# Linear attention with two MLPs on one core: state sums from contiguous 32-column pieces, with next-tile loads and groups moved in the order

## The chip, the cores and the metric

The kernel runs on one core of a Trainium2 chip. The metric is device time in microseconds (us) of one execution, lower is better. Three runs of the kernel before gave 975.25, 977.49 and 978.25 us; the median is 977.49 us.

## The reference, cut to what matters

```python
def _attn_ref(q, k, v, alpha):                 # 4 batches, 8 heads, 768 tokens, 48 features
    state = zeros((B, H, D, D))
    for t in range(S):
        state = alpha[:, :, t, :, None] * state + einsum('bhd,bhe->bhde', k[:, :, t], v[:, :, t])
        y[:, :, t] = einsum('bhd,bhde->bhe', q[:, :, t], state)

def _moe_ref(x, w_in, w_out):                  # 3072 x 384, hidden 2048
    h = x @ w_in
    return (h - tanh(h)) @ w_out

def _moe2_ref(x, w_in, w_out, alpha):
    h = x @ w_in
    return (maximum(h, 0) + alpha * minimum(h, 0)) @ w_out

reference = _moe2_ref(_moe_ref(_attn_ref(q, k, v, alpha)))
```

All inputs and outputs are float32.

## The kernel before, in words

The 768 tokens of each of the 4 batches are cut into 6 tiles of 128 tokens (tile 0 to tile 5). The first MLP runs tile by tile, then the second MLP runs tile by tile. A pass of one tile through one MLP is 32 **slots** (the table LAYER): an "in" slot computes one block of 128 hidden features, an "out" slot adds one block to the 384 outputs. Float32 is kept by splitting each operand into a high and a low part (w_hi, w_lo, x_hi, x_lo, g_hi, g_lo), so a slot is nine matmuls of 512 columns (L818 and L868 in "in" slots, L877, L878 and L881 in "out" slots). Slot 0 and slot 1 are "in", then they alternate, "in" on even and "out" on odd slots, and the last two are "out".

The attention of tile 0 runs alone at the start. The attention of tile a (1 to 5) runs **beside** the first MLP's pass of tile a-1: `beside(a)` places its steps in slots by three tables, and every engine walks through the same slots in the same order, with its part of the MLP first and its attention steps behind it. Nothing is scheduled at run time: an engine waits at a step until the semaphores allow it, and all that stands behind on that engine waits too. The steps of one tile are, in order:

- six score **groups** e = 1, 3, 4, 5, 6, 7 at the slots E_SLOTS[a] (L640, L646 on TensorE), with the products of decay factors on GpSimd (`product`, `grow`), the query factors and masks on VectorE (`begin`, `grow`, `mask`) and copies on ScalarE;
- "turn" 0 and 1 in the two slots behind group 7: VectorE turns k in 32 x 32 blocks (`dve.transpose`, L1317) into k_turned, once for tokens 0 to 63 and once for tokens 64 to 127; sixteen DMAs on SP's queue (`move_k_turned`, L501, eight for each half) then carry it to kT, where tokens are partitions;
- "ST" at slot ST_AT[a] (`state_products`, L800): k times v summed over tokens, for tokens 0 to 63 of this tile and for tokens 64 to 127 of the tile before. Each matmul has 64 rows of tokens, 64 columns of features of one head of a pair as weights, and 48 columns of v (or a cut of them). The 64 features stand 16 elements apart in kT (`kT_later`);
- "add" and "scale" on VectorE (L1336, L1329) bring the sums into the state, "place" on ScalarE (L1050 to L1052) copies the state beside v;
- "Y" 0 and 1 (`outputs`, L734), the outputs of the first and of the last 64 tokens, at ST_AT[a] + Y_BEHIND_ST. Y(0) writes the banks that the sums came in, so it waits until "add" 0 has read them (`state_added[0]`). Y(1) is followed by `split`, which makes x_hi and x_lo for the next pass.

SP issues the loads of tile a+1 in `loads_beside(a)`, in the order written there, each behind the waits that free its buffer. Its first wait there is for the sums of the tile before.

The first pass also prepares the first MLP's low weights w_lo on VectorE, one block in each of the slots that W_LO_BESIDE names; the "in" slot of block f waits for it.

In the trace an fp32 matmul of the program stands as two, so the 68 of ST in tiles 2 to 5 are 136 rows, with 136 weight loads (LDWEIGHTS), and the 34 of ST in tile 1 are 68.

Of the kernel before, what the change touches and what calls it, by code (L numbers as in the profile page):

```python
# [8 lines left out]
TILES = S // C  # L9
# [5 lines left out]
LANES = 2  # L15
# [22 lines left out]
def g_hi_block(h):  # L38
# [10 lines left out]
E_SLOTS = {1: (3, 7, 13, 16, 18, 20), 2: (1, 5, 10, 13, 16, 18), 3: (1, 5, 10, 13, 16, 18),  # L49
           4: (1, 5, 10, 13, 16, 18), 5: (1, 5, 10, 13, 16, 18)}  # L50
ST_AT = {1: 25, 2: 23, 3: 23, 4: 23, 5: 23}
FIRST_ST = 2
Y_BEHIND_ST = (3, 5)
# [72 lines left out]
W_LO_BESIDE = {0: [3], 1: [7], 2: [8], 9: [9], 11: [10], 17: [11], 18: [12], 22: [13], 23: [14], 24: [15]}  # L126
# [81 lines left out]
def attention_mlp(nc, q, q_first, a_odd, k, v, alpha, w_in1, w_out1, w_in2, w_out2, alpha2, x1, out):  # L208
    with ExitStack() as ctx:
# [56 lines left out]
        kT_later = kT[:, :, :].rearrange("p (h half) (f x) -> p h (half f) x", half=2, x=X)  # L266
# [211 lines left out]
        def _(sp):  # L478
# [25 lines left out]
            def load_q(a):  # L504

                for hh in range(2):
                    sp.dma_start(q_w[64 * hh:64 * hh + D, :, hh, :],
                                 q[(2 * a + hh) * D:(2 * a + hh + 1) * D, :].rearrange("p (x t) -> p x t", x=X)
                                 ).then_inc(ld_q[LANES], 16)
                past(sp, q_begun[LANES], Q_BEGUN * (a - 1))  # L510
# [11 lines left out]
            def load_second_tile():  # L522
# [3 lines left out]
                load_q(1)  # L526
                sp.wait_ge(y_done, B)
# [11 lines left out]
            def loads_beside(a):  # L539

                sp.wait_ge(st_done, LANES + a - 1)
                sp.wait_ge(turned[0], 2 * a)
                move_k_turned(0)
                if a < TILES - 1:
# [3 lines left out]
                    sp.wait_ge(tree_made[LANES], LATER_TREE * a)  # L548
                    sp.wait_ge(left_copied[LANES], LEFT_COPIES * a)
                    sp.wait_ge(k_grown[LANES], K_GROWN * a)  # L550
                    load_alpha(a + 1)
                    sp.wait_ge(turned[1], 2 * a)
                    load_k(a + 1)
                sp.wait_ge(st_done, LANES + a)
                load_v(1, a)
                if a < TILES - 1:
                    move_k_turned(1)
                    sp.wait_ge(ld_kT[0], MOVES * 16 * a)
                    load_odd(a + 1)
                    sp.wait_ge(y_chunk, 2 * a - 1)  # L560
# [59 lines left out]
        def _(pe):  # L620
# [161 lines left out]
            def state_products(a):  # L782
# [7 lines left out]
                for step, pair in enumerate(zip(U_ORDER[0], U_ORDER[1])):  # L790
                    if step == U_SHARED and a > 1:
                        pe.wait_ge(first_sums, a - 1)
                    for chunk, x in enumerate(pair):
# [3 lines left out]
                        for bank, first, es in u_places(chunk, x):  # L797
                            for hh in range(2):
                                v_first = VP * x + D * hh
                                mm = pe.matmul(U_BANK[bank][64 * hh:64 * hh + 64, first:first + es.stop - es.start],  # L800
                                               kT_later[rows, hh, :, x],
# [327 lines left out]
        def _(dve):  # L1129
# [149 lines left out]
            def attention(work, a):  # L1279
                n = a - 1  # L1280
                for what, i in work:
# [29 lines left out]
                    if what == "turn":  # L1311
# [3 lines left out]
                        for part in range(2):  # L1315
                            xs = slice(XL * part, XL * part + XL)
                            dve.transpose(  # L1317
                                k_turned[:, 2 * i:2 * i + 2, :].rearrange("p n (f x) -> p x n f", x=X)[:, xs],
# [339 lines left out]
```

## Time and profile before

| | |
|---|---|
| median of three runs | 977.49 us |
| time of the profiled execution | 974.93 us |
| its span, first to last instruction | 973.2 us |
| TensorE (PE) busy | 918.7 us, 94% |
| VectorE (DVE) busy | 572.7 us, 59% |
| ScalarE (ACT) busy | 331.3 us, 34% |
| GpSimd (POOL) busy | 198.7 us, 20% |
| mean granted TensorE clock | 0.970 |
| HBM read and written | 46.15 MB, 9.44 MB |

PE is the busiest engine over the whole span. The span falls into tile 0's attention (to about 43 us), the five passes that have attention beside them (to 512.88 us), one pass of the first MLP alone, and six passes of the second MLP, which have nothing beside them. The change touches only the five passes with attention.

### The profile page before, as it was taken

Reading aid. Unit: us, or ns where it says so; the run is one execution under the profiler, and the core shown is the slowest. Engines: PE = TensorE matmul, PEld = TensorE weight load, DVE = VectorE, ACT = ScalarE, POOL = GpSimd, SP = SyncE. Lnnn points to the kernel's source line nnn. Section 1 sums busy time; section 2 is a strip of 40 time slices with the busy share of each in tenths; the row PEclk is TensorE's granted clock in tenths of the full one; section 3 lists DMA queues with packets and bytes.
Section 4 is the critical chain, followed back from the end, with each engine's and each line's share of the span. In section 5 each row is a group of like instructions: output and inputs, shape, how many; then the busy total and the mean of one; then the engine's idle time right before and its main releaser. Section 6 shows DMA issues by size and latency. Waiting matters only on the chain.

```text
span 973.2 us, 22699 instructions
## 1 busy us (share of the span) xinstructions
PE 918.7 (94%) x9855; PEld 753.4 (77%) x9855; DVE 572.7 (59%) x749; ACT 331.3 (34%) x551; POOL 198.7 (20%) x179
## 2 busy tenths in 40 slices
PE   4799899969996999799999999999999999999998
PEld 3688687857785878687788888888888888888887
DVE  7988638832983298339743445555555555555553
ACT  6843443434243424342444451121121211211212
POOL 7763214402440234023402450000000000000000
PEclk9799999989998899899999999999999999999999
DMA  8640550081009100910008100010010010100000
GB/s 283 173 155 3 144 140 2 3 225 58 3 8 238 40 2 11 239 37 3 23 25 286 40 33 33 1 65 0 0 65 0 26 39 0 65 0 0 33 1 33
DMA packets 25429, 61.58 MB, mean 63 GB/s; under 512 B 3424, under 2 KB 11616, under 8 KB 22816
## 3 DMA queue, kind: packets, MB, share of 16 engines
q1 hardware_dynamic: 25136, 59.59, 20.5%
q8 instruction: 69, 1.13, 0.5%
q10 hardware_dynamic: 208, 0.72, 0.2%
q14 instruction: 16, 0.13, 0.0%
HBM read 46.15 MB, written 9.44 MB: 57 GB/s over the span
## 4 chain that ended last, share of the span: by engine, by line
PE 52%; DVE 1%; SPq 0%; issue 0%; DMA 0%; ACT 0%; DVEq 0%
PE ph L868 17%; PE acc L877 9%; PE ph L818 9%; PE acc L881 8%; PE acc L878 8%; SPq L501 0%; PE ps L646 0%; PE ps L734 0%; DVE prob L1184 0%; PE ps L800 0%; DVE q_w L1165 0%; DMA kT<-trees 0%; DVE trees L1317 0%; PE py L800 0%; DVE q_w L1175 0%
## 5 line engine op out<-in xcount | busy, mean ns | idle before, releaser
L1106 ACT ACTIVATE g_hi<-g 128x512 fp32r<-128x512 f32 x192 | 121.2, 631 | 449.1 <-PE acc L881 326.0
L1387 DVE TENSOR_TENSOR g_lo<-g,g_hi 128x512 fp32r<-128x512 f32 x192 | 147.7, 770 | 211.8 <-ACT g_hi L1106 211.3
L878 PE MATMUL acc<-g_hi,w_hi 128*128 128x512 f32 x576 | 226.0, 392 | 6.8 <-issue 6.8
L877 PE MATMUL acc<-g_hi,w_lo 128*128 128x512 f32 x576 | 228.7, 397 | 0.0
L868 PE MATMUL ph<-x_hi,w_hi 128*128 128x512 f32 x576 | 228.3, 396 | 0.0
L868 PE MATMUL ph<-x_lo,w_hi 128*128 128x512 f32 x576 | 227.6, 395 | 0.0
L881 PE MATMUL acc<-g_lo,w_hi 128*128 128x512 f32 x576 | 225.5, 392 | 0.0
L818 PE MATMUL ph<-x_hi,w_lo 128*128 128x512 f32 (+1 forms) x579 | 168.8, 401 | 10.8 <-issue 4.4
L818 PEld LDWEIGHTS ph<-x_hi,w_lo 128*128 128x128 f32 x579 | 108.1, 191 | 35.7 <-issue 8.9
L878 PEld LDWEIGHTS acc<-g_hi,w_hi 128*128 128x128 f32 x576 | 109.1, 189 | 29.1 <-issue 7.1
L868 PEld LDWEIGHTS ph<-x_hi,w_hi 128*128 128x128 f32 x576 | 110.4, 192 | 23.9
L868 PEld LDWEIGHTS ph<-x_lo,w_hi 128*128 128x128 f32 x576 | 110.5, 192 | 23.6
L877 PEld LDWEIGHTS acc<-g_hi,w_lo 128*128 128x128 f32 x576 | 109.2, 190 | 24.3 <-issue 0.2
L881 PEld LDWEIGHTS acc<-g_lo,w_hi 128*128 128x128 f32 x576 | 109.1, 189 | 23.3
L1373 DVE TENSOR_TENSOR g<-ph,g 128x512 f32<-128x512 f32 x96 | 66.0, 687 | 77.7 <-ACT g L1087 77.2
L1379 DVE TENSOR_SCALAR g<-ph,slope 128x512 f32<-128x512 f32 x96 | 72.0, 750 | 58.2 <-PE ph L868 58.2
L1087 ACT ACTIVATE g<-ph 128x512 f32<-128x512 f32 x96 | 57.1, 594 | 94.1 <-PE ph L868 93.7
L1382 DVE SCALAR_TENSOR_TENSOR g<-ph,g 128x512 f32<-128x512 f32 x96 | 66.4, 692 | 3.3
L1468 POOL TENSOR_TENSOR k_t<-k_t,trees 128x512 f32<-128x512 f32 x42 | 49.5, 1194 | 89.2 <-PE ps L646 86.7
L1175 DVE TENSOR_TENSOR q_w<-q_w,py 64x1024 f32<-64x1024 f32 (+1 forms) x46 | 52.8, 1149 | 1.6 <-PE ps L640 0.4
L646 PEld LDWEIGHTS ps<-q_w,k_t 128*32 128x32 f32 x3456 | 37.7, 112 | 20.1 <-issue 18.2
L646 PE MATMUL ps<-q_w,k_t 128*32 128x32 f32 (+1 forms) x3456 | 41.4, 206 | 10.3 <-DVE q_w L1175 4.1
(153 smaller groups left out, 660.9 us busy)
## 6 DMA issues: line engine op xcount, KB each, us to landing
a_t<-alpha SPq DMA_DIRECT2D x5, 1024.0 KB, 10.4
k_t<-k SPq DMA_DIRECT2D x5, 1024.0 KB, 14.7
v_s<-v SPq DMA_DIRECT2D x10, 512.0 KB, 8.7
kT<-trees SPq DMA_DIRECT2D x72, 64.0 KB, 2.0
x<-x_out SPq DMA_DIRECT2D x6, 768.0 KB, 3.6
trees<-x SPq DMA_DIRECT2D x6, 768.0 KB, 5.2
q_w<-q SPq DMA_DIRECT2D x10, 384.0 KB, 5.6
out<-prob SPq DMA_DIRECT2D x5, 768.0 KB, 3.8
```

The lines of the kernel that those rows point to most:

```text
L646: mm = pe.matmul(at[t, width * i0:width * i0 + width], k_t[:, x * C + t.start:x * C + t.stop], moving(x, t), start=True, stop=True)
L818: pe.matmul(ph[:, f % 2, cols], w_lo[:, f, kt * 128:(kt + 1) * 128], x_hi[:, kt, cols], start=(kt == 0 and cols.start == 0), stop=False)
L868: mm = pe.matmul(ph[:, f % 2, :], w_hi[:, f, kt * 128:(kt + 1) * 128], x[:, kt, :], start=False, stop=(x is x_lo and kt == KT - 1))
L877: pe.matmul(acc[:, m, :], w_lo[:, f, part], g_hi[:, f % 2, :], start=(f == 0), stop=False)
L878: pe.matmul(acc[:, m, :], w_hi[:, f, part], g_hi[:, f % 2, :], start=False, stop=False)
L881: mm = pe.matmul(acc[:, m, :], w_hi[:, f, part], g_lo[:, f % 2, :], start=False, stop=(f == NF - 1))
L1087: act.activation(g[:, f % 2, :], ph[:, f % 2, :], ACT.Tanh).then_inc(g_part, 1)
L1106: act.activation(g_hi[:, f % 2, :], g[:, f % 2, :], ACT.Copy).then_inc(g_hi_made, 1)
L1373: dve.tensor_tensor(g[:, f % 2, :], ph[:, f % 2, :], g[:, f % 2, :], ALU.subtract).then_inc(g_made, 1)
L1379: dve.tensor_scalar(g[:, f % 2, :], ph[:, f % 2, :], 0.0, slope[:, f:f + 1], ALU.min, ALU.mult).then_inc(g_part, 1)
L1382: dve.scalar_tensor_tensor(out=g[:, f % 2, :], in0=ph[:, f % 2, :], scalar=0.0, in1=g[:, f % 2, :], op0=ALU.max, op1=ALU.add).then_inc(g_m ...
L1387: dve.tensor_tensor(g_lo[:, f % 2, :], g[:, f % 2, :], g_hi[:, f % 2, :].bitcast(F32), ALU.subtract).then_inc(g_lo_made, 1)
```

## The change

Five edits go together.

1. The layout of kT (and of k_turned, which becomes it) is now pair by pair: the 32 features of one piece stand beside each other, where they stood 16 elements apart. VectorE's turns write 32 contiguous elements for a block. ST reads its weights in contiguous pieces of 32 columns, and so has four matmuls of 32 columns for a pair of heads where it had two of 64.
2. The groups of tiles 2 to 5 stand two slots later (3, 7, 12, 15, 18, 20 for 1, 5, 10, 13, 16, 18), their ST two slots later (25 for 23), and Y(0) and Y(1) two and four slots behind ST for three and five. In tile 1 the last two groups and ST stand one slot later.
3. SP's order changes: the loads of the query pairs and of alpha for tile a+1 come first, as soon as tile a's group 3 has let go of their buffers; the load of k and the second eight moves of kT come behind Y(1) of tile a.
4. GpSimd's first product of a tile no longer waits for the moves of kT; its second does.
5. w_lo of block 13 is made in slot 20 for slot 22; blocks 14 and 15 in slots 24 and 25 for 23 and 24.

```diff
-E_SLOTS = {1: (3, 7, 13, 16, 18, 20), 2: (1, 5, 10, 13, 16, 18), 3: (1, 5, 10, 13, 16, 18),
-           4: (1, 5, 10, 13, 16, 18), 5: (1, 5, 10, 13, 16, 18)}
-ST_AT = {1: 25, 2: 23, 3: 23, 4: 23, 5: 23}
+E_SLOTS = {1: (3, 7, 13, 16, 19, 21), 2: (3, 7, 12, 15, 18, 20), 3: (3, 7, 12, 15, 18, 20),
+           4: (3, 7, 12, 15, 18, 20), 5: (3, 7, 12, 15, 18, 20)}
+ST_AT = {1: 26, 2: 25, 3: 25, 4: 25, 5: 25}
 FIRST_ST = 2
-Y_BEHIND_ST = (3, 5)
+Y_BEHIND_ST = (2, 4)
...
-W_LO_BESIDE = {0: [3], 1: [7], 2: [8], 9: [9], 11: [10], 17: [11], 18: [12], 22: [13], 23: [14], 24: [15]}
+W_LO_BESIDE = {0: [3], 1: [7], 2: [8], 9: [9], 11: [10], 17: [11], 18: [12], 20: [13], 24: [14], 25: [15]}
...
             def loads_beside(a):
 
-                sp.wait_ge(st_done, LANES + a - 1)
+                n = a - 1
+                if a < TILES - 1:
+                    load_pairs(a + 1)
+                    sp.wait_ge(tree_made[LANES], LATER_TREE * n + 2)
+                    sp.wait_ge(k_grown[LANES], K_GROWN * n + 2 * K_PARTS)
+                    sp.wait_ge(left_copied[LANES], LEFT_COPIES * n + 1)
+                    load_alpha(a + 1)
+                sp.wait_ge(st_done, LANES + n)
                 sp.wait_ge(turned[0], 2 * a)
                 move_k_turned(0)
                 if a < TILES - 1:
                     sp.wait_ge(q_copied, Q_COPIED * a)
                     sp.wait_ge(q_last, Q_LAST * a)
                     load_q(a + 1)
-                    sp.wait_ge(tree_made[LANES], LATER_TREE * a)
-                    sp.wait_ge(left_copied[LANES], LEFT_COPIES * a)
-                    sp.wait_ge(k_grown[LANES], K_GROWN * a)
-                    load_alpha(a + 1)
-                    sp.wait_ge(turned[1], 2 * a)
-                    load_k(a + 1)
                 sp.wait_ge(st_done, LANES + a)
                 load_v(1, a)
                 if a < TILES - 1:
+                    sp.wait_ge(y_chunk, 2 * a)
+                    sp.wait_ge(turned[1], 2 * a)
                     move_k_turned(1)
+                    load_k(a + 1)
                     sp.wait_ge(ld_kT[0], MOVES * 16 * a)
                     load_odd(a + 1)
-                    sp.wait_ge(y_chunk, 2 * a - 1)
                     load_v(0, a + 1)
...
-                            for hh in range(2):
-                                v_first = VP * x + D * hh
-                                mm = pe.matmul(U_BANK[bank][64 * hh:64 * hh + 64, first:first + es.stop - es.start],
-                                               kT_later[rows, hh, :, x],
+                            for r in range(4):
+                                v_first = VP * x + D * (r // 2)
+                                mm = pe.matmul(U_BANK[bank][32 * r:32 * r + 32, first:first + es.stop - es.start],
+                                               kT[rows, r, 32 * x:32 * x + 32],
                                                v_s[chunk][rows, v_first + es.start:v_first + es.stop], start=True, stop=True)
...
-                                k_turned[:, 2 * i:2 * i + 2, :].rearrange("p n (f x) -> p x n f", x=X)[:, xs],
+                                k_turned[:, 2 * i:2 * i + 2, 32 * xs.start:32 * xs.stop].rearrange("p n (x f) -> p x n f", f=32),
...
-                            pool.wait_ge(ld_kT[0], MOVES * 16 * n)
-                            pool.wait_ge(ld_kT[1], MOVES * 16 * n)
                         product(None, 1)
...
+                    if l == 1:
+                        past(pool, ld_kT[0], MOVES * 16 * n)
+                        past(pool, ld_kT[1], MOVES * 16 * n)
```

SP's queue, the loads beside one of the tiles 2 to 4, before (kT<-trees x8 are the eight moves of a half of the turned k, q_w, q_pairs, a_t, k_t, trees<-a_odd and the last v_s are loads for the next tile, the first v_s is this tile's):

```order
L501 DMA kT<-trees 32x512 x8
L507 DMA q_w<-q 48x2048 x2
L511 DMA q_pairs<-q_first 128x1024
L514 DMA a_t<-alpha 128x2048
L517 DMA k_t<-k 128x2048
L495 DMA v_s<-v 64x2048
L501 DMA kT<-trees 32x512 x8
L520 DMA trees<-a_odd 128x1024
L495 DMA v_s<-v 64x2048
```

The same queue now:

```order
L512 DMA q_pairs<-q_first 128x1024
L515 DMA a_t<-alpha 128x2048
L500 DMA kT<-trees 32x512 x8
L506 DMA q_w<-q 48x2048 x2
L494 DMA v_s<-v 64x2048
L500 DMA kT<-trees 32x512 x8
L518 DMA k_t<-k 128x2048
L521 DMA trees<-a_odd 128x1024
L494 DMA v_s<-v 64x2048
```

Two loads went ahead of the first eight moves; k_t went from ahead of this tile's v_s to behind the second eight moves, which themselves now wait for Y(1).

PE, the end of the slot ahead of Y(0) (L734, L739 after) in a tile from 2 to 5, before: an "in" slot stands there, the third slot behind ST.

```order
L878 MATMUL acc<-g_hi,w_hi 128x512
L881 MATMUL acc<-g_lo,w_hi 128x512
L818 MATMUL ph<-x_hi,w_lo 128x512 x3
L868 MATMUL ph<-x_hi,w_hi 128x512
L868 MATMUL ph<-x_lo,w_hi 128x512
L868 MATMUL ph<-x_hi,w_hi 128x512
L868 MATMUL ph<-x_lo,w_hi 128x512
L868 MATMUL ph<-x_hi,w_hi 128x512
L868 MATMUL ph<-x_lo,w_hi 128x512
L734 MATMUL ps<-prob,v_s 32x64 x12
```

And now, where an "out" slot stands there, the second slot behind ST:

```order
L873 MATMUL ph<-x_lo,w_hi 128x512
L882 MATMUL acc<-g_hi,w_lo 128x512
L883 MATMUL acc<-g_hi,w_hi 128x512
L886 MATMUL acc<-g_lo,w_hi 128x512
L882 MATMUL acc<-g_hi,w_lo 128x512
L883 MATMUL acc<-g_hi,w_hi 128x512
L886 MATMUL acc<-g_lo,w_hi 128x512
L882 MATMUL acc<-g_hi,w_lo 128x512
L883 MATMUL acc<-g_hi,w_hi 128x512
L886 MATMUL acc<-g_lo,w_hi 128x512
L739 MATMUL ps<-prob,v_s 32x64 x12
```

Y(0) has one slot less between itself and ST.

## Rows read from the trace of the kernel before

**Rows 1.** Waits of PE over the span: us in total, times, longest.
```profile
PE py L800 <- DMA kT<-trees: 7.7, 4, 2.0
PE ps L734 <- issue: 7.1, 1, 7.1
PE acc L878 <- issue: 6.8, 1, 6.8
PE ph L818 <- issue: 4.4, 1, 4.4
PE ph L818 <- DVE w_lo L1351: 4.2, 1, 4.2
```

**Rows 2.** Windows: five passes beside attention of tiles 1 to 5, one alone.
```profile
core 0: us, PE busy (x) PEld busy (x) DVE busy (x) ACT busy (x) POOL busy (x), PEclk, DMA share, GB/s
42.93:138.49 95.56, 91.05 (x1401) 74.39 (x1400) 71.62 (x86) 43.40 (x72) 36.77 (x28) 0.96 0.42 119
138.49:234.53 96.04, 86.37 (x1386) 70.32 (x1384) 57.25 (x72) 35.92 (x61) 25.81 (x22) 0.95 0.27 73
234.53:331.59 97.06, 87.71 (x1386) 71.27 (x1385) 56.84 (x71) 35.81 (x61) 25.80 (x22) 0.93 0.27 72
331.59:425.84 94.25, 87.30 (x1386) 70.84 (x1384) 56.83 (x71) 35.83 (x61) 25.78 (x22) 0.95 0.28 75
425.84:512.88 87.04, 84.47 (x1386) 69.16 (x1384) 54.26 (x68) 35.82 (x61) 23.92 (x21) 0.98 0.08 23
512.88:578.32 65.44, 65.44 (x290) 54.21 (x289) 29.20 (x33) 32.72 (x50) 25.40 (x14) 1.00 0.35 121
```

**Rows 3.** Windows: tile 2's ST, tile 3's wait, tile 5's ST; wait to wait.
```profile
199.50:204.00 4.50, 4.12 (x136) 4.05 (x136) 0.00 (x0) 0.00 (x0) 0.00 (x0) 0.89 1.01 184
...
309.70:316.50 6.80, 0.03 (x1) 0.00 (x0) 1.08 (x2) 1.01 (x3) 0.00 (x0) 0.69 1.04 218
...
487.00:500.00 13.00, 12.85 (x271) 11.21 (x275) 4.46 (x11) 4.44 (x7) 0.00 (x0) 0.87 0.17 43
...
220.45:316.50 96.05, 86.71 (x1392) 70.50 (x1392) 56.84 (x71) 36.69 (x63) 25.52 (x22) 0.94 0.30 78
316.50:413.86 97.36, 90.41 (x1392) 73.36 (x1393) 57.52 (x72) 36.45 (x62) 25.84 (x23) 0.93 0.27 73
```

**Rows 4.** The page's list of DMA queues: packets, MB, share of 16 engines.
```profile
q8 instruction: 69, 1.13, 0.5%
```

**Rows 5.** Windows of one line: tile 1's ST, a group, Y: PE, PEld, PEclk.
```profile
116.10:120.20 4.10, 4.08 (x68) 4.01 (x68) 1.00 1.02 371
...
468.10:469.50 1.40, 1.30 (x128) 1.19 (x128) 1.00 0.00 0
...
498.40:500.50 2.10, 1.99 (x128) 1.82 (x128) 1.00 0.03 8
```

**Rows 6.** Groups by line: VectorE's turns, and a 128x512 operation with contiguous output.
```profile
L1317 DVE STREAM_TRANSPOSE trees<-k_t 128x512 f32<-128x512 f32 x18 | 17.8, 1064 | 0.2
...
L1373 DVE TENSOR_TENSOR g<-ph,g 128x512 f32<-128x512 f32 x96 | 66.0, 687 | 77.7 <-ACT g L1087 77.2
```

**Rows 7.** Timeline of SP beside tile 2: start, us, what.
```profile
193.43 4.96 SPq L501 DMA_DIRECT2D kT<-trees  x8
```

**Rows 8.** Tile 5, end of ST to Y(0): timeline, the chain's last row.
```profile
491.42 1.15 DVE L1336 TENSOR_TENSOR state<-ps,state 128x480 f32<-128x480 f32 x4 [6.61 <-PE ps L800]
...
492.61 0.84 ACT L1050 ACTIVATE v_s<-state 48x768 f32<-48x768 f32 x1 [6.70 <-DVE state L1336]
...
495.89 0.95 DVE L1329 TENSOR_TENSOR state<-state,whole 128x768 f32<-128x768 f32 x1
...
497.91 0.18 DVE L1336 TENSOR_TENSOR state<-py,state 128x32 f32<-128x32 f32 x1
...
498.55 1.93 PE ps L734 x128
```

**Rows 9.** The load of k, source view.
```profile
DMA to landing us min/median/max: 6.8/14.7/15.9
```

More of the change, by code:

```diff
@@ L265, in attention_mlp @@
         kT_first = kT[:, :, :].rearrange("p r c -> p (r c)").rearrange("p (b c) -> p b c", b=B)
-        kT_later = kT[:, :, :].rearrange("p (h half) (f x) -> p h (half f) x", half=2, x=X)
         state = sb("state", [128, X, D])
@@ L509, in load_q, with load_pairs @@
                                  ).then_inc(ld_q[LANES], 16)
+            def load_pairs(a):
                 past(sp, q_begun[LANES], Q_BEGUN * (a - 1))
@@ L526, in load_second_tile @@
                 load_q(1)
+                load_pairs(1)
                 sp.wait_ge(y_done, B)
```

## The prediction

> **What bounds the kernel now.** I read the waits of PE first, then windows by pass, then the timeline of the places where a wait ends. PE is busy nearly all the time, so only what PE does or waits for counts. Its waits that this change can reach are four kinds [rows 1]: 7.7 us for the moves of kT, in four waits of about 1.9 (tiles 2 to 5, just ahead of ST); three waits called "issue", 7.1, 6.8 and 4.4 us; and 4.2 us for a w_lo in tile 1. By pass [rows 2], those beside tiles 2, 3 and 4 take 96.04, 97.06 and 94.25 us, that beside tile 5, which loads no next tile, 87.04. The excess over tile 5 is 26.2 us: 18.3 are the three "issue" waits, 7.9 the lower granted clock (0.93 to 0.95 against 0.98) that comes with them. A pass alone takes 65.44 us, so a slot is 65.44 / 32 = 2.05 us.
>
> I take the "issue" waits as PE waiting for its own code. In tile 3's wait PE starts one matmul in 6.8 us while the DMA engines are full (share 1.04); in tile 5, at share 0.17, the same stretch has no such wait [rows 3]. From the first dry point to the second and from the second to the third PE runs 1392 matmuls both times [rows 3], so it runs dry at the same distance in its program. And the instruction queue brought 69 packets of 16 KB [rows 4], through the same DMA engines as the loads.
>
> **The change part by part.**
>
> *The loads (edit 3).* q, pairs, alpha, k, this tile's v, eight moves, odd alpha and the next v were queued between the start of ST and Y(1). Now only q (0.75 MB) and this tile's v are. At the 184 GB/s of tile 2's ST [rows 3] q is through in 4 us, and no queue is left when Y(0) needs code. The three "issue" waits go: -18.3, and the clock with them: -7.9. What comes next: pairs and alpha, 1.5 MB, now move between groups 3 and 4; PE may want code there. Bounds: 0 to 2 us in each of tiles 2 to 4; I take 0.5, +1.5.
>
> *ST (edit 1).* Now 136 matmuls over two halves of rows take 4.1 us [rows 3] and tile 1's 68 over one half take as long [rows 5]: 60 ns a matmul on one half, shared well between the halves. The tile's weights stand 64 bytes apart. A group's 128 matmuls with contiguous 32-column weights and 32 moving columns take 1.30 us, 10.2 ns each, and Y's 128, with 64 moving columns, 1.99 us, 15.5 ns [rows 5]; for 48 columns I take 12.5. Tile 1 now has 136 on one half: 1.7 us for 4.1, -2.4. Tiles 2 to 5 have 272 on two halves: 3.4 us if the halves share nothing, 1.7 if they share as today; I take 1.7, as today's ratio is nearest. But 272 matmuls and 272 weight loads are 544 instructions, twice today's in under half the time (3 ns each), and q's load fills the DMA engines beside them. In tile 2 to 4 I let PE wait until q is nearly through: ST 4.7 us, +0.5 each over now; in tile 5, without q, 2.9, -1.3. Sum -2.2. Ends: 1.7 everywhere (-12), and 8.4 (below).
>
> By the Trainium skill (TensorE: Matmul & The Clock Gate, "Wait — 56ns, not 53.3ns?") no two matmuls start closer than about 25 ns, however few columns they have; by it ST would take 6.8 us and the sum would come out near 964. The group row above shows 10 ns in this kernel, so I go by the row.
>
> *The turns (edit 1).* A turn takes 1064 ns and writes with the 64-byte step; a 128x512 operation of VectorE with contiguous output takes 687 [rows 6]. Two turns precede the first eight moves, two steps of 0.99; at 0.69 they gain 0.6 us, at no gain 0. The moves themselves take 4.96 us to issue [rows 7] and are unchanged; group 7 and ST keep their distance of five slots. So the wait ahead of ST falls from 1.9 to 1.3: -0.6 in tiles 2 to 5, -2.4.
>
> *Tile 1 (edits 2 and 5).* w_lo of block 13 comes two slots earlier on VectorE, ahead of the last masks and turns that held it: -4.2. The wait for kT then shows, which it hid: between 0 and 2.5 us; I take +2.0. Of the 3.8 us that tile 1 loses to the clock (0.96 over 95.56 us), I give back 1.0.
>
> *Y(0) one slot nearer to ST (edit 2).* This speaks against the change. In tile 5 the sums are there at 491.42; "add" 1 ends, ScalarE places from 492.61, VectorE scales from 495.89, the last piece of "add" 0 ends at 498.09, and Y(0) starts at 498.55, just behind it [rows 8]. That chain is 6.7 us behind ST, its order on VectorE and ScalarE is as before, and none of it gets shorter. Two slots are 4.1 us, so PE will wait 2.6 at Y(0), where three slots covered the chain. Behind it stand the rest of the pass. Today a lower clock between ST and Y(0) costs 1.7 us (0.87 over 13 us [rows 3]); that falls inside the new wait, but the wait may be followed by a stretch of low clock in turn. Net I take +2.0 in tiles 2 to 5, +8.0; ends 0.9 and 4.3 each. In tile 1 "add" 1 and its place are missing and ST is followed by an "out" slot: no wait.
>
> *k behind Y(1) (edit 3).* SP now waits for Y(1), issues eight moves in 5 us, then k. k landed 6.8 us behind its issue at best, with another megabyte ahead of it, and 14.7 in the median [rows 9]. Group 1 comes six slots, 12.3 us, behind Y(1) (five, 10.2, in the pass from tile 1 to tile 2). Without that megabyte (2.8 us at the 371 GB/s of tile 1's ST [rows 5]) 4.0 is the low end; I take 5.9, so k is there 11.0 us behind Y(1): 0, and +0.8 for tile 2. Odd alpha, next, is wanted only behind group 1, by GpSimd.
>
> *The rest at nothing.* Groups two slots later keep their distances, so their covers are the same; GpSimd's first product moves into time when it idles.
>
> **Sum.** -18.3 -7.9 +1.5 -2.2 -2.4 -4.2 +2.0 -1.0 +8.0 +0.8 = -23.7 us, from the profiled execution's 974.93: 951.2. That execution is 2.6 below the median of the runs (977.49), from which the sum gives 953.8. I forecast **952**.
>
> **Rivals.**
> - *The code is always there.* Nothing in tile 5 shows a wait for code at DMA share 0.17, so ST might never wait: 1.7 us in tiles 2 to 5 and nothing at group 4, -9.0 -1.2 -1.5: 940. Against: ST would use code faster than any stretch of today. The Trainium skill (Runtime: NRT & Kernel Launch, "Instruction fetch mechanics") says that code comes in blocks of 256 instructions while the block before runs, so that crossing a block is mostly hidden; the three waits of today contradict it under full DMA engines.
> - *Code is late again elsewhere.* The burst behind Y(1), or that at group 4, starves PE in tiles 2 to 4 by at least the smallest of today's waits, 4.4 for my 0.5: +11.7, 964. For: the bytes are the same. Against: the slots there use 18 instructions in 2 us.
> - *A matmul's price does not fall with its columns.* At today's 31 ns ST takes 8.4 us in tiles 2 to 5, and 4.1 in tile 1: +11.1 +5.5 +2.4, 971. Against: the group row. The rule of the Trainium skill that stands at ST above is a milder form of this rival.
> - *k is late: slower.* If k needs its median of 14.7 us, it lands 19.8 us behind Y(1): PE waits 7.5 us at group 1 of tiles 3 to 5 and 9.6 in tile 2, 984. It turns slower than before from a landing about 13 us behind the issue. For: moves, k, odd alpha and v share the queue. Against: the median was taken behind 2.3 MB of q, pairs and alpha, and only eight moves are ahead now.
>
> **How the numbers follow.** Forecast 0.52 (943 to 960), code always there 0.20, code late 0.13, price 0.07, k late 0.06, others 0.02. The range 937 to 967 takes in the first three with their bounds and leaves out the last ones and the tails, 0.2. A measurement of this kernel can tell about 0.3%, 2.9 us, from no change: faster 0.91, slower 0.06, the rest 0.03.
>
> **What would show it.** In the profile after: no "issue" wait of PE between ST and Y(1); the passes beside tiles 2 to 4 within 2 us of that beside tile 5; turns near 0.7 us; ST short in tile 1, and with a gap in its middle in tiles 2 to 4; PE waiting at Y(0) for VectorE's "add", four times 2 to 3 us; no wait for w_lo. I am wrong if Y(0) does not wait, if ST in tile 5 is longer than now, or if group 1 waits for k.

## The result, and the profile after

| | before | after |
|---|---|---|
| median of four runs each, side by side | 976.59 us | 964.56 us (961.22 to 969.18) |
| time of the profiled execution | 974.93 us | 961.22 us |
| its span | 973.2 us | 959.5 us |
| TensorE (PE) busy | 918.7 us | 905.5 us |
| VectorE busy | 572.7 us | 559.0 us |
| mean granted TensorE clock | 0.970 | 0.977 |

The ratio of the medians is 0.988, with a 95% interval of 0.983 to 0.993: faster by 12 us, where 952 and so some 25 us were forecast. The profiled execution after is the fastest of its four; the steps of the sum are judged against that one execution (961.22, where the sum gave 951.2).

The waits of PE after, to be held against [rows 1] (us in total, times, longest; L805 is ST, L739 is Y, L651 the groups, L823 an "in" slot):

```profile
PE ps L805 <- issue: 16.9, 4, 4.9
PE ps L739 <- DVE state L1341: 7.2, 4, 1.8
PE py L805 <- DMA kT<-trees: 5.0, 4, 1.3
PE ps L651 <- issue: 4.5, 4, 1.3
...
PE ph L823 <- DVE w_lo L1356: 2.5, 1, 2.5
```

The three "issue" waits of 18.3 us between ST and the slots behind Y are gone, and four others of 16.9 us stand in their place, all at one line: ST itself. The windows by pass (columns as in [rows 2]: stretch, length, busy time of PE, PEld, DVE, ACT, POOL, granted clock, DMA share, GB/s), for the five passes beside tiles 1 to 5:

```profile
43.42:133.26 89.84, 87.13 (x1469) 70.69 (x1468) 69.09 (x86) 43.48 (x72) 36.95 (x28) 0.98 0.36 99
133.26:226.06 92.80, 83.78 (x1521) 68.16 (x1520) 54.65 (x72) 35.88 (x61) 26.00 (x22) 0.98 0.28 77
226.06:318.24 92.18, 83.70 (x1521) 68.13 (x1520) 53.76 (x71) 35.93 (x61) 25.34 (x22) 0.98 0.28 77
318.24:410.13 91.89, 83.76 (x1522) 68.18 (x1520) 53.77 (x71) 35.92 (x61) 25.35 (x22) 0.98 0.27 77
410.13:499.18 89.05, 83.63 (x1522) 68.13 (x1521) 51.83 (x68) 35.92 (x61) 23.22 (x21) 0.98 0.17 49
```

The clock is back at 0.98 in all of them. Beside tile 5, which lost nothing to loads before, the pass became 2 us longer.

Windows of ST alone (L805; PE and PEld busy with the number of instructions, granted clock, DMA share, GB/s): tile 1, then tile 2 in three pieces, then tile 5 in three pieces.

```profile
116.70:118.40 1.70, 1.63 (x136) 1.49 (x136) 1.00 1.02 174
198.35:200.60 2.25, 2.04 (x200) 1.91 (x200) 1.00 0.98 193
200.60:205.30 4.70, 0.00 (x0) 0.00 (x0) 1.00 0.38 61
205.30:206.60 1.30, 1.18 (x72) 0.99 (x72) 0.50 0.06 13
474.25:476.40 2.15, 2.04 (x200) 1.91 (x200) 1.00 0.04 8
476.40:478.50 2.10, 0.00 (x0) 0.00 (x0) 0.97 0.00 0
478.50:479.80 1.30, 1.18 (x72) 0.99 (x72) 0.50 0.05 13
```

A matmul takes 10 to 12 ns, as forecast, and tile 1's 136 take 1.63 us for the 4.1 before. But in tiles 2 to 5 PE stops each time behind exactly 200 of 272 matmuls, and in the tiles shown it runs the other 72 at half the clock. ST takes 8.1 us in tile 2 for 4.2 before, and 5.4 in tile 5. In tile 5 no load moves (share 0.00), and PE still waits 2.2 us.

The same stretch of tile 2 in pieces of 1 us (same columns) shows when q's load ends:

```profile
201.40:202.40 1.00, 0.00 (x0) 0.00 (x0) 1.00 0.80 123
202.40:203.40 1.00, 0.00 (x0) 0.00 (x0) 1.00 0.12 16
...
204.40:205.40 1.00, 0.04 (x6) 0.04 (x9) 0.95 0.00 0
```

Nearly all of q is through at about 202.6 (its last packet ends at 203.2), and PE gets going at 205.36, 2.7 us after 202.6.

The smaller steps: the turns and the landing of k, each from its source view.

```profile
L1322 DVE STREAM_TRANSPOSE trees<-k_t x18: 668/670/712, 108.2 to 467.2; 128x512 f32<-128x512 f32 x18
```

```profile
DMA to landing us min/median/max: 5.0/5.3/6.9
```

A turn takes 670 ns for 1064 [rows 6], k lands in 5.3 us for 14.7 [rows 9]. The next two views are timelines of VectorE (start, us): in tile 2, where PE starts Y(0) at 213.69, and in tile 1, where PE waits for a w_lo until 112.89:

```profile
206.57 1.15 DVE L1341 TENSOR_TENSOR state<-ps,state 128x480 f32<-128x480 f32 x4 [9.51 <-PE ps L805]
...
211.13 0.95 DVE L1334 TENSOR_TENSOR state<-state,whole 128x768 f32<-128x768 f32 x1
...
213.15 0.18 DVE L1341 TENSOR_TENSOR state<-py,state 128x32 f32<-128x32 f32 x1
```

```profile
108.23 2.48 DVE L1322 STREAM_TRANSPOSE trees<-k_t 128x512 f32<-128x512 f32 x4
110.63 0.74 DVE L1392 TENSOR_TENSOR g_lo<-g,g_hi 128x512 fp32r<-128x512 f32 x1
111.29 0.68 DVE L1378 TENSOR_TENSOR g<-ph,g 128x512 f32<-128x512 f32 x1
111.89 0.94 DVE L1356 TENSOR_TENSOR w_lo<-w_raw,w_hi 128x768 fp32r<-128x768 f32 x1
```

The first shows the chain that holds Y(0) [rows 8]: add 1, scale at 211.13, and the end of add 0 at 213.33; "place" runs on ScalarE in between (207.76 to 209.78). The second shows the four operations of the two turns, then the w_lo of block 14, which PE wanted at 110.35.

### The profile page after: what moved, and what is told of

It is laid out like the page before. It is cut to its first block, busy times and chain, and to the rows that moved or that the text cites. A ratio compares the mean times of both kernels' runs of the same rounds, so it can differ in the third digit from the quotient of the medians.

```text
span 959.5 us, 23927 instructions
## 1 busy us (share of the span) xinstructions
PE 905.5 (94%) x10467; PEld 742.0 (77%) x10467; DVE 559.0 (58%) x749; ACT 331.5 (35%) x551; POOL 197.5 (21%) x179
## 4 chain that ended last, share of the span: by engine, by line
PE 87%; DVE 4%; issue 4%; SPq 2%; DMA 2%; ACT 1%; POOL 0%; DVEq 0%; POOLq 0%
PE ph L873 26%; PE ph L823 14%; PE acc L882 13%; PE acc L883 12%; PE acc L886 12%; PE ps L651 4%; SPq L500 2%; PE ps L739 2%; DVE prob L1189 1%; PE ps L805 1%; DMA kT<-trees 1%; DVE trees L1322 1%; DMA q_early<-q 1%; ACT g L1092 1%; PE py L805 1%
## 5 line engine op out<-in xcount | busy, mean ns | idle before, releaser
L1392 DVE TENSOR_TENSOR g_lo<-g,g_hi 128x512 fp32r<-128x512 f32 x192 | 143.9, 750 | 190.2 <-ACT g_hi L1111 189.9
L823 PE MATMUL ph<-x_hi,w_lo 128*128 128x512 f32 (+1 forms) x579 | 168.5, 400 | 2.7 <-DVE w_lo L1356 2.5
L823 PEld LDWEIGHTS ph<-x_hi,w_lo 128*128 128x128 f32 x579 | 107.8, 191 | 26.1 <-DVE w_lo L1356 3.0
L1092 ACT ACTIVATE g<-ph 128x512 f32<-128x512 f32 x96 | 57.1, 595 | 94.1 <-PE ph L873 93.6
L1473 POOL TENSOR_TENSOR k_t<-k_t,trees 128x512 f32<-128x512 f32 x42 | 46.9, 1131 | 93.2 <-PE ps L651 88.6
L651 PEld LDWEIGHTS ps<-q_w,k_t 128*32 128x32 f32 x3456 | 38.0, 113 | 17.6 <-issue 15.6
L651 PE MATMUL ps<-q_w,k_t 128*32 128x32 f32 (+1 forms) x3456 | 41.8, 207 | 7.9 <-issue 4.5
```

Of the source, the lines that this page charges most:

```text
L651: mm = pe.matmul(at[t, width * i0:width * i0 + width], k_t[:, x * C + t.start:x * C + t.stop], moving(x, t), start=True, stop=True)
L823: pe.matmul(ph[:, f % 2, cols], w_lo[:, f, kt * 128:(kt + 1) * 128], x_hi[:, kt, cols], start=(kt == 0 and cols.start == 0), stop=False)
L1092: act.activation(g[:, f % 2, :], ph[:, f % 2, :], ACT.Tanh).then_inc(g_part, 1)
L1392: dve.tensor_tensor(g_lo[:, f % 2, :], g[:, f % 2, :], g_hi[:, f % 2, :].bitcast(F32), ALU.subtract).then_inc(g_lo_made, 1)
```

## The experiments

The theory after this reading: ST's doubled code runs dry. ST has 544 instructions (272 matmuls and as many weight loads) for 3 us; PE has code for the first 400 of them, and the next piece comes 2 to 5 us late. Rivals: the stop is a wait for a load or a semaphore; or the shortfall lies in the wait at Y(0), in tile 1, or in the scatter between runs. All runs at a glance (start is where the first pass begins; then the passes beside tiles 1 to 5, from the profiled execution; the ratio is to the kernel before, run beside it; a0, e1, e2 and e3 ran side by side, so did e4, e5, e6 and e8, and so did e9, e10 and e11):

| run | median us | ratio, 95% interval | start | 1 | 2 | 3 | 4 | 5 |
|---|---|---|---|---|---|---|---|---|
| before | 976.6 | 1 | 42.9 | 95.6 | 96.0 | 97.1 | 94.3 | 87.0 |
| after | 964.6 | 0.988 (0.983 to 0.993) | 43.4 | 89.8 | 92.8 | 92.2 | 91.9 | 89.1 |
| a0 the change again | 965.6 | 0.989 (0.987 to 0.991) | 44.7 | 91.0 | 93.6 | 93.0 | 91.9 | 89.0 |
| e1 strided again | 965.2 | 0.989 (0.987 to 0.992) | 43.3 | 94.9 | 94.2 | 92.3 | 90.2 | 89.2 |
| e2 q behind ST | 955.7 | 0.980 (0.977 to 0.982) | 43.3 | 89.2 | 91.7 | 89.2 | 88.9 | 89.0 |
| e3 code shift | 987.1 | 1.011 (1.009 to 1.013) | 51.3 | 93.6 | 96.0 | 96.1 | 95.8 | 92.2 |
| e4 halves | 941.3 | 0.966 (0.963 to 0.969) | 43.6 | 89.9 | 88.1 | 85.9 | 85.7 | 85.9 |
| e5 Y later | 960.3 | 0.986 (0.982 to 0.989) | 44.0 | 90.4 | 91.9 | 92.1 | 91.5 | 87.2 |
| e6 loads alone | 961.8 | 0.986 (0.983 to 0.988) | 42.7 | 96.0 | 95.1 | 89.8 | 89.7 | 88.7 |
| e8 halves apart | 943.2 | 0.967 (0.965 to 0.970) | 43.3 | 94.4 | 83.4 | 86.6 | 85.3 | 86.0 |
| e9 apart, q ahead | 935.0 | 0.957 (0.955 to 0.959) | 45.1 | 92.5 | 83.6 | 86.1 | 84.4 | 83.3 |
| e10 apart, q behind | 942.5 | 0.966 (0.963 to 0.969) | 42.9 | 93.2 | 85.8 | 88.4 | 85.5 | 83.3 |
| e11 chain early | 937.3 | 0.960 (0.957 to 0.964) | 43.9 | 93.0 | 85.5 | 86.5 | 83.9 | 84.0 |

**The change again.** No edit.

> The changed kernel once more, unedited, as the yardstick of this set. Both theories: 961 to 969 us, the spread of its four runs, and the 'issue' waits of PE at the state sums (L805) again 4.9 us in each of tiles 2 to 4 and 2.2 us in tile 5, each behind 200 of the 272 matmuls. If the spread comes from the state sums, the waits there differ between this profile and the first by as much as the times do.

Measured: 965.6 us; the gap in ST again behind 200 matmuls, 4.5, 5.2, 4.9 and 2.2 us. The profiled span is 4.1 us longer than the first, and ST is no part of it: 1.3 of it lie in the start, 1.1 beside tile 1 and 1.7 beside tiles 2 and 3. What makes the runs of the change differ by 8 us was not found.

**Is it code? The shift.**

```diff
+                for _ in range(36):
+                    pe.matmul(acc[:, 1, 0:32], w_hi[:, 0, 0:128], w_hi[:, 0, 0:32], start=True, stop=True)
                 for _ in range(count):
                     pe.matmul(acc[:, 1, :], w_hi[:, 0, 0:128], w_hi[:, 0, 0:512], start=True, stop=True)
```

> 36 matmuls of 32 columns (36 weight loads with them, 72 instructions of PE in all) more at the start, where tile 0's attention leaves PE idle; nothing else changes, and no result depends on them. Theory (PE holds its code in blocks of 256 instructions, and ST runs over the end of the last block that is there): 72 more instructions ahead put ST 72 instructions further into a block, so the gap inside ST comes 36 matmuls earlier, behind 164 instead of 200, in all of tiles 2 to 5. The time stays within 3 us of the changed kernel. Rival (the gap is a wait for a load, a buffer or a semaphore of the program): it stays behind 200 matmuls.

Windows of ST in tile 2 and, last, the first piece in tile 5:

```profile
209.25:211.00 1.75, 1.72 (x164) 1.59 (x164) 1.00 0.87 192
211.00:216.00 5.00, 0.00 (x0) 0.00 (x0) 0.69 0.51 79
216.00:217.70 1.70, 1.59 (x108) 1.41 (x108) 0.50 0.05 10
496.50:498.30 1.80, 1.72 (x164) 1.59 (x164) 1.00 0.05 9
```

The stop comes behind 164 matmuls, in all four tiles. No wait that the program states has moved; only the place of the instructions in the code has. So the stop is PE's code, and the rival falls.

Counted from the start of the program, the stop has not moved at all. These windows reach from there to the stop in tile 2: before (where it stands in Y(0), behind 121 of its 128 matmuls), after, and in this run (busy time of PE and of PEld, each with its number of instructions, then the other engines):

```profile
0.00:213.41 213.41, 188.01 (x3507) 152.55 (x3507) 157.20 (x204) 105.87 (x185) 90.38 (x97) 0.94 0.42 124
0.00:200.45 200.45, 178.34 (x3509) 143.81 (x3509) 148.92 (x195) 102.04 (x179) 92.71 (x98) 0.92 0.42 123
0.00:211.00 211.00, 188.29 (x3509) 153.59 (x3509) 147.51 (x195) 102.19 (x179) 90.76 (x98) 0.98 0.39 116
```

Three programs stop behind the same 3507 to 3509 matmuls (and as many weight loads), at different work. So the code comes in blocks with fixed ends, and 400 instructions is where one ended in ST, not how many PE holds. The instruction queue brings 73 packets of 16 KB after (1.20 MB), for 69 before [rows 4]. In the pass beside tile 5 of the change it brings 12 (packets, MB, share):

```profile
q8 instruction: 12, 0.20, 0.9%
```

That is for 1522 matmuls and 1521 weight loads, 254 instructions a packet. The Trainium skill (Runtime: NRT & Kernel Launch, "Instruction fetch mechanics") speaks of blocks of 256 instructions, which agrees with the 254 counted here. It calls their crossing mostly hidden; ST in tile 5 shows 2.2 us with no load beside it, and the measurement decides.

The packets' own times show why PE waits. In tile 5 of the change one moves from 475.92 to 477.17 us, and PE goes on at 478.55. In tile 2 it moves only from 202.44, as q's load runs out, to 204.01, and PE goes on at 205.36. As an estimate from the count, PE enters its last block before the stop 254 instructions earlier, 73 matmuls into ST, at about 475.0 and 199.1. From there to going on it takes 3.6 us in tile 5 and 6.3 behind q's load, and ST uses a block up in 1.4 us.

The time was expected to stay within 3 us, and it rose by 21.5. The 36 matmuls themselves took 7.9 us (218 ns each, with 128-column weights) on the path of the start, which came 6.6 us later. The passes grew by 2.3 to 3.9 us each, 15.3 in sum, with five new "issue" waits in "in" slots (7.6 us), four of them just behind Y(0), and more low clock (47.8 us at half clock over the five passes, where the unedited change beside it has 13.7). The same program with its code 72 instructions further on loses 15 us in the passes. The new waits say that where the ends of the blocks fall against the dense pieces is part of this; how the 15 us divide between them and the clock was not measured.

**Does q's load make it longer?**

```diff
+                sp.wait_ge(st_done, LANES + a)
+                load_v(1, a)
                 if a < TILES - 1:
                     sp.wait_ge(q_copied, Q_COPIED * a)
                     sp.wait_ge(q_last, Q_LAST * a)
                     load_q(a + 1)
-                sp.wait_ge(st_done, LANES + a)
-                load_v(1, a)
```

> The load of q for the next tile (0.75 MB) is issued behind ST and behind this tile's v, not ahead of ST. Theory (code comes late through DMA engines that are full): the gap inside ST of tiles 2 to 4 falls from 4.9 us to the 2.2 us of tile 5, which has no q load: -2.7 x3 = -8 us against the changed kernel, and still behind 200 matmuls. Rival one (the load has no part in it): 4.9 us stay, no change. Rival two (the wait moves with the load): the 2.7 us appear between ST and Y(0) as an 'issue' wait there, where PE already waits 1.8 us for VectorE, so that the gain is 0 to 3 us.

Measured: 955.7 us, 9.9 less than the change beside it. ST in tile 2, in three windows:

```profile
198.20:200.30 2.10, 2.04 (x200) 1.90 (x200) 1.00 0.03 8
200.30:202.20 1.90, 0.00 (x0) 0.00 (x0) 1.00 0.00 0
202.20:203.20 1.00, 0.89 (x72) 0.76 (x72) 1.00 0.00 0
```

Without q the stop lasts 1.9 us instead of 4.9 (1.9 to 2.2 in the four tiles), still behind 200, and no "issue" wait came at Y(0), where the wait for VectorE came to 10.1 us in total (8.1 in the change beside it). The load makes the late code later, but is not what makes it late. Where the other 72 matmuls run at full clock, ST's matmuls take 2.04 + 0.89 = 2.9 us.

**Edit 1 undone.**

```diff
-                            for r in range(4):
-                                v_first = VP * x + D * (r // 2)
-                                mm = pe.matmul(U_BANK[bank][32 * r:32 * r + 32, first:first + es.stop - es.start],
-                                               kT[rows, r, 32 * x:32 * x + 32],
+                            for hh in range(2):
+                                v_first = VP * x + D * hh
+                                mm = pe.matmul(U_BANK[bank][64 * hh:64 * hh + 64, first:first + es.stop - es.start],
+                                               kT_later[rows, hh, :, x],
```

with the turns' old layout.

> Edit 1 undone, all else of the change kept: ST again has 64-column weights with the 64-byte step, 136 matmuls and 136 weight loads in tiles 2 to 5 for 272 and 272. Theory (the doubled code of ST runs out, and that costs more than the shorter matmuls give): no 'issue' wait inside ST, ST 4.2 us in each of tiles 2 to 5 (now 8.1 in tiles 2 to 4 and 5.4 in tile 5) and 4.1 in tile 1 (now 1.6), the wait for the moves of kT 1.9 for 1.24: -3.9 x3 -1.2 +2.5 +0.7 x4 = -7.6 us against the changed kernel, 957. Rival (the wait in ST is for something else, q's load or a semaphore, and does not depend on the number of instructions): the wait of 4.9 us stays, ST takes 4.2 + 4.9, and the kernel is 5 to 10 us slower than the changed one.

Measured: no stop in ST, 4.1 to 4.2 us in every tile, as the theory had it. But the time is that of the change (965.2 against 965.6), not 7.6 us less. Its waits (L740 is Y there, L824 and L874 the "in" slots) show why:

```profile
PE ps L740 <- issue: 3.7, 2, 1.9
PE ph L824 <- DVE w_lo L1357: 3.7, 1, 3.7
...
PE ph L874 <- issue: 2.1, 1, 2.1
...
PE ph L824 <- issue: 1.6, 1, 1.6
```

7.4 us of code waits stand at Y and beside it in tiles 2 to 4, and tile 1 loses its 3.9 us again. Half the code moved the stops, it did not end them. So the contiguous pieces give nothing by themselves in this order of loads: what ST saves it waits.

**The loads alone.** The kernel before with edits 3 and 4 and nothing else (their part of the change's diff).

> The kernel before with edits 3 and 4 alone (the new order of SP's loads, and GpSimd's wait for the moves at its second product): 64-column weights with the step, old slots, old w_lo. The prediction's step taken by itself: the three 'issue' waits (18.3 us) go and the low clock with them (7.9 us); group 1 stands three slots behind Y(1) in the pass from tile 1 to 2 and five in the others, so it waits for k about 5 us in tile 2 and 1 us in tiles 3 to 5: -26 + 8 = 958. Rival (a wait for code moves to where the next load is instead of going; with the step undone alone it showed as 4 us in tile 2 and 1.5 to 2 in tiles 3 and 4): 5 to 10 us of 'issue' waits stay, with their low clock: 965 to 970.

Measured: 961.8 us, 14.4 less than before: two of the five edits give about what all five do (the intervals of the ratios overlap). Windows beside tiles 2 to 4:

```profile
138.63:233.77 95.14, 87.46 (x1386) 71.34 (x1385) 56.90 (x72) 35.98 (x61) 25.48 (x22) 0.93 0.28 77
233.77:323.53 89.76, 85.01 (x1386) 69.27 (x1385) 56.04 (x71) 35.86 (x61) 25.26 (x22) 0.98 0.28 78
323.53:413.21 89.68, 85.44 (x1386) 69.81 (x1385) 56.08 (x71) 35.82 (x61) 25.32 (x22) 0.96 0.27 78
```

The pass beside tile 2 gains 0.9 us only: group 1, three slots behind Y(1), waits 4.2 us there, until 147.02, just behind the landing of k at 146.93, and Y waits 1.3 for code. The other two gain 7.3 and 4.6, to within 2 to 3 us of tile 5's 87.0. The step was right in kind, and its size lies between the theory's 958 and the rival's 965: "issue" waits of 0.8 to 1.3 us stay at other places. The later groups of edit 2 are what k needs.

**Y a slot later.**

```diff
-Y_BEHIND_ST = (2, 4)
+Y_BEHIND_ST = (3, 5)
```

> Y(0) and Y(1) three and five slots behind ST, as before the change, all else of the change kept. Theory (Y(0) waits because two slots are shorter than the chain of add, place and scale): PE's four waits of 1.8 us for VectorE's add go, -7.2; Y(1), and with it the moves, k and odd alpha, come one slot later, so group 1 of the next tile waits for k by up to 1 us in tiles 3 to 5 and 3 us in tile 2 (now 1.0 to 1.5 there): +2 to +5. The gap in ST stays. 958 to 963 against 965.6. Rival (the wait at Y(0) hides a wait for code, which shows when the first goes): an 'issue' wait of 1 to 2 us at Y(0) takes its place, no gain, or a loss with k's delay.

Measured: 960.3 us, 5.3 less than a0, which did not run beside it; by the ratios it is 3 us less, and their intervals overlap. In the profile, the waits at Y(0) are gone in tiles 2 to 4 and 0.7 in tile 5; group 1 waits 0.3 to 0.8 us. The stop in ST stays, 5.5, 5.4, 4.5 and 2.1 us. So the distance made a wait of its own, with no wait for code hidden behind it.

**ST in two halves.** The sums over the tile before (tokens 64 to 127) go one slot ahead, with add 1 behind them, which waits for that half alone; the second half waits for add 1 before it writes the bank that both share. The code is the same 272 matmuls.

```diff
-    slots[st].append(("ST", 0))
     if a > 1:
-        slots[st].append(("add", 1))
+        slots[st - 1] += [("ST", 1), ("add", 1)]
+    slots[st].append(("ST", 0))
...
+                    if chunk == 0 and x == X - 1 and a > 1:
+                        pe.wait_ge(state_added[1], len(U_ADDS[1]) * (a - 1))
```

> ST of tiles 2 to 5 in two halves: the sums over the previous tile's tokens 64 to 127, which need none of this tile's moves, in slot 24 with VectorE's add 1 behind them, and those over this tile's tokens 0 to 63 in slot 25 as before. The instructions are the same 272 matmuls and 272 weight loads, with the nine matmuls of a slot between the halves. Theory (ST uses its code faster than it is brought; the time between the halves lets the next block land): the 'issue' wait in ST falls from 4.9 us in tiles 2 to 4 and 2.2 in tile 5 to 0 to 2 us each; the two halves take 1.63 us each as tile 1's do, 3.3 together for 2.8 to 3.2 of matmuls now; Y(0) no longer waits for VectorE (now 1.8 us), since add 1 and the first place are done before ST ends. Sum -9 to -17, -7, +1 against the changed kernel at 965.6: 943 to 951. Rival (the same code comes through the same full DMA engines, so PE waits for it as long, only elsewhere): only the wait at Y(0) goes, 958 or more, with 'issue' waits of 13 us or more in total at the second half or at Y.

Measured: 941.3 us, below the range that was given, and 24 less than a0 by the medians, 22 by the ratios. No "issue" wait is left in ST. Windows beside tiles 2 to 5:

```profile
133.50:221.64 88.14, 83.24 (x1522) 67.42 (x1521) 57.73 (x72) 35.85 (x61) 26.55 (x22) 1.00 0.29 81
221.64:307.50 85.86, 82.86 (x1521) 67.54 (x1520) 53.79 (x71) 35.96 (x61) 25.38 (x22) 1.00 0.31 83
...
393.24:479.11 85.87, 82.78 (x1522) 67.54 (x1520) 51.93 (x68) 35.93 (x61) 23.23 (x21) 1.00 0.18 51
```

PE has as many matmuls as after, the granted clock is 1.00, and the stops are gone, with q's load ahead of ST as in the change. The block still ends inside a dense piece: by the count of instructions, 64 matmuls into the second half. But the slot of nine matmuls between the halves now lies between that end and the one before it, so 3.9 to 4.5 us pass from one to the other. In tile 5 that is enough by itself. In tiles 2 to 4 something else helps: the packet now moves ahead of most of q's load (in tile 2 from 199.24 to 200.28 us, with q issued at 199.49 and 200.52). What was expected of Y(0) was wrong: its wait stayed at 1.8 us, since scale still stood a slot behind ST. The wait for kT, of which nothing was said, fell to 0.6 us or less in tiles 2 to 5: the first half runs while the moves land.

**Towards a better version.** The halves at slots 24 and 26, the first place and scale between them, Y at 27 and 29:

```diff
     if a > 1:
-        slots[st - 1] += [("ST", 1), ("add", 1)]
-    slots[st].append(("ST", 0))
...
+        slots[st - 2] += [("ST", 1), ("add", 1)]
+    slots[st - 2].append(("place", 0))
+    slots[st - 1].append(("scale", 0))
+    slots[st] += [("ST", 0), ("add", 0)]
+    slots[st + 1].append(("place", 1))
```

The first of these runs (e8) also has q behind ST and w_lo of block 14 in slot 21.

> What the theories give if all of them hold: the halves of ST at slots 24 and 26 in tiles 2 to 5, with add 1, the first place and the scale between them, Y(0) and Y(1) at slots 27 and 29 in every tile, q's load behind ST as in the run that moved it alone, and w_lo of block 14 made in slot 21 for 24. Theory: no wait in ST beyond 1 us, none for the moves of kT (now 1.24, a slot more of time), none at Y(0) (the chain behind the second half is add 0 alone, 1.3 us beside an out slot of 2.05), none for w_lo (now 2.5), 0 to 1 for k in tile 2. From the run with q behind ST (955.7) that is -1.9 x4 -1.2 x4 -2.5 x4 -2.5 = -25, less 1 to 3 us of longer halves: 932 to 936. Rival (code late through full engines): 5 to 10 us of 'issue' waits at Y or behind it, 938 to 946.

Measured: 943.2, in the rival's range. The pass beside tile 2 took 83.4 us, nearly all of it PE's work, but the one beside tile 1 94.4. VectorE there:

```profile
108.26 1.10 DVE L1357 TENSOR_TENSOR w_lo<-w_raw,w_hi 128x768 fp32r<-128x768 f32 x1 [3.26 <-ACT w_hi L1117]
```

The w_lo needs the high part, which ScalarE makes a slot later than I had put it: VectorE stood 3.3 us, the turns behind it came late, and PE waited 5.3 us for kT. The two next runs put block 14 back in slot 24, and one of them q ahead of ST.

> As the run with the halves of ST at slots 24 and 26 and q's load behind ST, with w_lo of block 14 in slot 24 again and nothing else changed. Theory for tile 1: the pass beside it goes back from 94.4 to 90 us, the rest stays: 938 to 940, and 1.9 us of 'issue' wait at Y(0) in two or three tiles. Rival (the wait for the moves in tile 1 comes from the new place of q or Y, not from w_lo): 94 us stay, 943.

> As the run with the halves of ST at slots 24 and 26, but with w_lo of block 14 in slot 24 again, and with q's load ahead of ST, where the change has it. Theory for tile 1 (the low part of block 14 was made in slot 21, ahead of ScalarE's high part in slot 22, so VectorE stood still and the turns with it, and PE waited 5.3 us for the moves): the pass beside tile 1 goes back from 94.4 to 90 us. Theory for q (a load of 0.75 MB just ahead of a piece of code makes it late, wherever it stands; behind ST it met the code of Y(0), which waited 1.9 us in tiles 3 and 4): the 'issue' waits at Y(0) of tiles 3 and 4 go, and the gap inside ST stays away because the halves are apart; the passes beside tiles 2 to 5 take 83.4 to 85.5 us. 934 to 937. Rival: the code of Y waits all the same, 938 to 940.

Measured: 942.5 with q behind and 935.0 with q ahead. The wait for kT in tile 1 went in both, so it was w_lo's; yet that pass fell to 93.2 and 92.5 only, since 2.1 and 2.4 us of code wait stand in its Y (and 6.8 us of low clock in the first). With q behind, the stops of 1.6 to 2.4 us in tiles 2 to 4 lie 15 or 16 matmuls into Y(1); the expectation of the run called this Y(0), which was wrong. With q ahead they are 0.5 to 0.9 us, some 35 matmuls into Y(0). The two places are 127 matmuls apart, with their weight loads 254 instructions: one block. With q ahead the block that Y(0) needs is late, with q behind it the next one. Windows of this fastest kernel, beside tiles 2 to 5:

```profile
137.53:221.17 83.64, 83.10 (x1522) 67.58 (x1520) 53.72 (x71) 35.92 (x61) 25.40 (x22) 1.00 0.30 83
221.17:307.31 86.14, 82.93 (x1521) 67.64 (x1520) 53.70 (x71) 35.92 (x61) 25.34 (x22) 1.00 0.30 82
307.31:391.73 84.42, 83.07 (x1522) 67.57 (x1520) 53.76 (x71) 35.91 (x61) 25.38 (x22) 1.00 0.31 84
391.73:475.02 83.29, 82.63 (x1521) 67.51 (x1520) 51.91 (x68) 35.81 (x61) 23.25 (x21) 1.00 0.18 53
```

It takes 0.957 of the kernel before. So where q is best depends on what dense piece stands next: ahead of an undivided ST it costs 9.9 us, and behind divided halves, ahead of Y, it costs 7.5.

The last keeps the halves at 24 and 25 and brings only the chain forward (the first place in slot 24, scale in 25).

> As the run with the halves of ST in slots 24 and 25 (941.3), but with the first place behind add 1 in slot 24 and the scale in slot 25 ahead of add 0, so that the second half of ST is followed by add 0 and the second place alone. Theory (there Y(0) still waited 1.8 us because the scale stood in slot 26, behind VectorE's part of an in slot): the four waits of 1.8 us go, -7: 934, and no wait takes their place. Rival (the wait covers one for the code of Y, which then shows): 'issue' waits of 1 to 2 us at Y(0), 937 to 941.

Measured: 937.3, 4.1 less than e4, which did not run beside it (the intervals of the ratios overlap), at the lower end of the rival's range. The rival holds in part: Y(0) waits 0.5 and 0.7 us for code in tiles 2 and 3 and not at all in tiles 4 and 5.

## Why the prediction was wrong

By pass, the sum set against what was measured in the profiled execution. The predicted values come from [rows 2] and the terms: for tile 1, 95.56 - 5.6; for tiles 2 to 4, tile 5's 87.04, +0.5 for group 4, +0.5 for ST, -0.6 for kT, +2.0 for Y(0), and 0.8 more in tile 2; for tile 5, 87.04 - 1.3 - 0.6 + 2.0.

| pass beside tile | predicted | measured |
|---|---|---|
| 1 | 90.0 | 89.84 |
| 2 | 90.2 | 92.80 |
| 3 | 89.4 | 92.18 |
| 4 | 89.4 | 91.89 |
| 5 | 87.1 | 89.05 |

The miss is 2 to 3 us in each pass that has an undivided ST of 272 matmuls, 9.7 in all; the start adds 0.5. The rest, to 964.56, is the scatter of the runs. Two more of the prediction's signs failed: the passes beside tiles 2 to 4 are 2.8 to 3.8 us longer than that beside tile 5, where it allowed 2, and PE still waits for a w_lo.

- **The step that failed: ST in tiles 2 to 5** (+0.2 of the sum; the rest of its -2.2 is tile 1's). The mechanism was there, a gap in the middle, with ST running out of code beside q; its size was not. Of 4.7 us predicted against 8.1 measured, the matmuls took 2.9 at full clock where I took 1.7: the two halves share little, and the other end, 3.4, was the nearer one (tile 1's one half takes 1.63). The wait took 4.9 where the prediction left 3.0 by letting it end with q. It had the end of q about right (4.7 us behind ST's start at 198.40, 203.1, for 202.6 to 203.2 measured); but q's load holds up the packet of code itself, which starts only as q runs out, and PE went on 2.7 us after 202.6. The last 0.3 is the half clock behind the stop. In tile 5 2.9 was predicted against 5.4 measured: 1.2 of the difference for the matmuls, 1.0 for the wait (2.2 for 1.2) and 0.3 for the clock. By the prediction's own condition ("ST in tile 5 is longer than now": 5.4 us for 4.2) the step was wrong. ST is 3.4 x3 + 2.5 = 12.7 us over its term; the other terms together came out 3 us better than forecast.
- **The "issue" waits and the clock** (-18.3, -7.9): gone from their places as said. Taken alone (e6), the loads gave 14.4 us, after k's delay at group 1 had taken back some 5; there much of the low clock stayed (0.93 beside tile 2). The burst at group 4, priced at 1.5, cost 0.6 once here; in the later runs, where less else waits, 0.4 to 2.3 us show there.
- **The turns and the wait for kT** (-2.4): 670 ns for 690 forecast, 1.2 to 1.3 us for 1.3. Right.
- **Y(0)** (+8.0): four waits of 1.8 us for VectorE's add. Right in place; in e5, with a slot more, 0.7 of their 7.2 us is left.
- **Tile 1** (-5.6): right by luck, as two errors cancel. The wait for w_lo stayed at 2.5: I moved block 13 ahead of the turns and overlooked that block 14 now stands behind them. It hid the wait for kT, forecast at 2.0, which therefore did not show.
- **k** (+0.8): a landing in 5.3 us, and a wait of 0.98 at group 1 of tile 2. Right; the rival of late k never came near. (The prediction names a wait of group 1 for k as a sign of being wrong, though its own sum has 0.8 of it.)
- **The rivals.** "Code is late again elsewhere" (964) is the one that came, though in ST and not behind Y(1) or at group 4, where it was looked for, so that its time of 964 fits by chance. "The price of a matmul does not fall" is out (10 to 12 ns). The floor of about 25 ns in the Trainium skill (TensorE: Matmul & The Clock Gate, "Wait — 56ns, not 53.3ns?") would also have come out near 964. Tile 1's 136 matmuls in 1.63 us, 12 ns each, contradict it for these tiles: the right time by it would have been an accident.

So the change gained 26 us at the old places and in the clock, some 6 in tile 1 and 3 at kT, and paid 7 us at Y(0), 1 for k and 13 in ST of tiles 2 to 5 (29.7 us for 16.9), where the sum had 0.2.

## What to carry to other kernels

A dense run of small matmuls can have a second price, its instructions: count them (weight loads too). In this kernel a block of some 254 took about 3.6 us to be ready from when PE entered the block ahead of it, and 6.3 behind a load; a piece that uses a block up in 1.4 us stopped for the difference, and one with a slot of long matmuls in between did not. Halving the matmul time at twice the instructions gained nothing here; putting a slot of long matmuls between two halves of the same code gained 22 to 24 us. When an operation is moved ahead of a hold-up, look at what now stands behind it, and whether its own input is made by then.

## What was not expected of the hardware

- PE waited 1.9 to 2.2 us for code with the DMA engines at share 0.00 to 0.05, so a quiet moment does not hide a block when ST uses up the one before in 1.4 us.
- The stop stood at the same count of PE's instructions, 3507 to 3509 matmuls from the start, in three programs with different work there.
- Adding 72 instructions to PE's program, at its start, made each of the five passes 2.3 to 3.9 us longer.
- In contiguous 32-column pieces, matmuls with 48 moving columns came 10 to 12 ns apart, on one half of the rows (1.63 us / 136 = 12 ns) nearly as fast as on both (2.04 us / 200 = 10 ns).
